# Weight tiles of the first layer 24 bytes further apart, with the areas behind them moved

**Profiler page.** How to read it: one execution, slowest core, us unless ns; L and a number is a source line. 1 busy time by engine, 2 the same in 40 slices (tenths; PEclk the granted TensorE clock), 3 DMA queues, 4 the chain that set the end, 5 groups by cost and what they waited for, 6 DMA issues and landing times.

```text
span 891.4 us, 16965 instructions
## 1 busy us (share of the span) xinstructions
PE 881.1 (99%) x6848; PEld 753.4 (85%) x6848; DVE 544.6 (61%) x747; ACT 364.7 (41%) x594; POOL 269.8 (30%) x304
## 2 busy tenths in 40 slices
PE   8999999999999999999999999999999999999997
PEld 6788888888888888888888888998888999888997
DVE  8678656555555555433645687765778755677422
ACT  4534433333233333334344554444454344455332
POOL 7255422223222231020003344342353332342041
PEclk9999999999999999999999999999999999999999
DMA  9988536635255241023005121125121023120012
GB/s 141 189 147 150 93 48 126 94 70 95 50 90 99 28 72 55 1 72 124 1 1 177 54 71 45 36 63 178 54 71 63 19 71 102 50 73 25 10 45 81
DMA packets 184028, 67.57 MB, mean 76 GB/s; under 512 B 148493, under 2 KB 182414, under 8 KB 183950
## 3 DMA queue, kind: packets, MB, share of 16 engines
q1 hardware_dynamic: 176912, 61.38, 31.0%
q10 hardware_dynamic: 7038, 5.12, 2.5%
HBM read 52.69 MB, written 9.44 MB: 70 GB/s over the span
## 4 chain that ended last, share of the span: by engine, by line
PE 94%; DVE 2%; SPq 1%; ACT 1%; POOL 1%; DMA 1%; issue 1%; ACTq 0%; POOLq 0%
PE banks L965 10%; PE banks L967 10%; PE banks L966 10%; PE banks L862 8%; PE banks L863 7%; PE banks L866 7%; PE banks L846 7%; PE banks L847 7%; PE banks L848 7%; PE banks L1013 5%; PE banks L1019 5%; PE banks L1014 5%; PE banks L765 1%; PE banks L778 1%; PE banks L741 1%; PE banks L788 1%
## 5 line engine op out<-in xcount | busy, mean ns | idle before, releaser
L1544 DVE TENSOR_TENSOR partial<-banks,partial 128x512 f32<-128x512 f32 x144 | 98.5, 690 | 81.5 <-PE banks L967 76.3
L1215 ACT ACTIVATE partial<-banks 128x512 f32<-128x512 f32 x144 | 86.3, 599 | 132.6 <-PE banks L967 128.1
L1406 DVE TENSOR_TENSOR g_lo<-banks,g_hi 128x512 fp32r<-128x512 f32 x94 | 65.1, 692 | 115.7 <-ACT g_hi L1077 115.7
L1077 ACT ACTIVATE g_hi<-banks 128x512 fp32r<-128x512 f32 x94 | 56.4, 600 | 148.6 <-PE banks L866 109.3
L862 PE MATMUL banks<-g_hi,weights 128*128 128x512 f32 x288 | 114.8, 399 | 0.0
L846 PE MATMUL banks<-xT,weights 128*128 128x512 f32 x288 | 112.7, 391 | 1.4 <-DVE weights L411 0.8
L863 PE MATMUL banks<-g_hi,weights 128*128 128x512 f32 x288 | 112.2, 390 | 0.0
L847 PE MATMUL banks<-xT,weights 128*128 128x512 f32 x288 | 112.1, 389 | 0.0
L848 PE MATMUL banks<-xT,weights 128*128 128x512 f32 x288 | 112.1, 389 | 0.0
L965 PE MATMUL banks<-x_parts,factor_slots 128*128 128x512 f32 x264 | 102.8, 390 | 0.1
L967 PE MATMUL banks<-x_parts,factor_slots 128*128 128x512 f32 x264 | 102.7, 389 | 0.0
(11 more groups left out here) (149 smaller groups left out, 1643.3 us busy)
## 6 DMA issues: line engine op xcount, KB each, us to landing
stage<-in_moe_w_a SPq DMA_DIRECT2D x18, 384.0 KB, 3.3
stage<-in_moe_w_b SPq DMA_DIRECT2D x18, 384.0 KB, 3.2
out_raws<-in_moe_w_out SPq DMA_DIRECT2D x36, 192.0 KB, 2.4
rkv<-in_v SPq DMA_DIRECT2D x24, 192.0 KB, 4.4
x_dram<-stage SPq DMA_DIRECT2D x6, 768.0 KB, 3.5
xT<-x_dram SPq DMA_DIRECT2D x6, 768.0 KB, 5.8
xT<-y_pad SPq DMA_DIRECT2D x22, 144.0 KB, 2.8
rkv<-in_k SPq DMA_DIRECT2D x12, 192.0 KB, 3.5
```

The source lines that it names most:

```text
L1544: nc.vector.tensor_tensor(part, round_banks[q % 2][at][:, :], part, ALU.add).then_inc(summed, 1)
```

**Old kernel.**

| | before |
|---|---|
| time, median of 2 runs | 892.6 us (891.93 to 893.26) |
| profiled execution: its own time | 893.15 us |
| profiled execution: span | 891.4 us |
| TensorE matmuls busy | 881.1 us, 99%, 6,848 of them |
| TensorE weight loads busy | 753.4 us, 85% |
| VectorE / ScalarE / GpSimd busy | 544.6 / 364.7 / 269.8 us |
| granted TensorE clock | 1.0 |
| chain of waits: share of TensorE | 94% |

**Computes.**

```python
for t in range(S):                       # r, k, v: (4, 8, 768, 48)
    cur = einsum('bhd,bhe->bhde', u[None] * kt, vt)
    y[:, :, t] = einsum('bhd,bhde->bhe', rt, state + cur)
    state = w[None, :, :, None] * state + einsum('bhd,bhe->bhde', kt, vt)
x = y.transpose(0, 2, 1, 3).reshape(3072, 384)
h = maximum(x @ w_in, 0)                 # w_in: (384, 2048)
x = (h * h) @ w_out                      # first layer: (2048, 384)
return ((x @ w_a) * (x @ w_b)) @ w_out2  # second: (384, 1536) twice, (1536, 384)
```

**Change tried.** The stride of a weight tile becomes `TILE`, 1,542 words (6,168 bytes) in place of 1,536, so `weights` grows by 96 words, or 384 bytes a partition, and `out_parts` with it; the slots in `out_parts` begin at word 216 in place of 120. `LATE_SIZE`, which was rounded up to a multiple of 128 words (5,760), is 5,664 words, so `out_raws`, the last area on the bytes of `rkv`, is 384 bytes shorter, and what follows keeps its address.

```diff
+    TILE = 2 * W1 + 6
-    LATE_SIZE = -(-2 * RKV // P) * P
+    LATE_SIZE = 2 * RKV
     X2_TILES, PRODUCTS_AT = FACTORS, FACTORS * 2 * BT
-    OUT_AT = 120
-    X2_ROOM = -(-PRODUCTS_AT // (2 * W1))
+    OUT_AT = 216
+    X2_ROOM = -(-PRODUCTS_AT // TILE)
...
-        with nc.sbuf_tensor("weights", [P, N1 * 2 * W1], F32R) as weights:
+        with nc.sbuf_tensor("weights", [P, N1 * TILE], F32R) as weights:
             pass
         x2_parts = sb("x2_parts", [P, PRODUCTS_AT], F32R)
         products_raw = sb("products_raw", [P, N2 * HALVES * BT])
-        out_parts = sb("out_parts", [P, N1 * 2 * W1 - PRODUCTS_AT - N2 * HALVES * BT], F32R)
+        out_parts = sb("out_parts", [P, N1 * TILE - PRODUCTS_AT - N2 * HALVES * BT], F32R)
...
         def weight_parts(i):
-            part = lambda o, n: weights[:, i * 2 * W1 + o:i * 2 * W1 + o + n]
+            part = lambda o, n: weights[:, i * TILE + o:i * TILE + o + n]
...
             def up(n, f):
-                to, at = weights, f * 2 * W1
+                to, at = weights, f * TILE
...
             def down(n, f):
-                to, at = weights, f * 2 * W1
+                to, at = weights, f * TILE
```

More of the change, by code:

```diff
@@ L73, in attention_ffn_kernel @@
     assert B == 4 and BT == 512 and H * D == DM and KT == PAIRS - 1
-    LATE_SIZE = -(-2 * RKV // P) * P
+    LATE_SIZE = 2 * RKV
     X2_TILES, PRODUCTS_AT = FACTORS, FACTORS * 2 * BT
-    OUT_AT = 120
-    X2_ROOM = -(-PRODUCTS_AT // (2 * W1))
-    assert LATE_SIZE >= 4 * FACTOR_HALF + 2 * DM and PRODUCTS_AT + N2 * HALVES * BT + OUT_AT + OUT_SLOTS * 2 * DM <= N1 * 2 * W1
+    OUT_AT = 216
+    X2_ROOM = -(-PRODUCTS_AT // TILE)
+    assert LATE_SIZE >= 4 * FACTOR_HALF + 2 * DM and PRODUCTS_AT + N2 * HALVES * BT + OUT_AT + OUT_SLOTS * 2 * DM <= N1 * TILE
     assert ROUNDS == 2 * (N2 // 2) and KT == 3
```

**Estimate beforehand.** The prediction took TensorE's gapless matmuls to bound the kernel where the change acts. Unchanged matmul pace, weight loads within their slack and mostly hidden VectorE work summed to 0 us, so 892.6 us again, range 890.0 to 897.0.

**Outcome.** The kernel now needs 1.5% more time.

The change makes the kernel slower: 906.59 us (906.58 to 906.59, 2 runs) against 892.6 us, ratio 1.0151 with a 95% interval of 1.0134 to 1.0168.

A forecast was written before the change was run, and what follows sets the result against it.

The forecast's parts named there:

- TensorE bounds the kernel without gaps: First layer: matmuls follow each other without a gap, 0.2267 us each; TensorE idle ahead of a weight tile's first use only 0.8 us.
- time can only change if an access costs otherwise at its new address: Whole kernel: no instruction added or removed, lengths, strides inside a tile and waits unchanged; 0 us on the path.
- VectorE's split: Early in the run: 959 ns, 16 times; 10% more, an estimate, would be 1.5 us and mostly hidden.
- the second layer's matmuls of 384 columns keep their pace: Second layer: matmuls reading out_parts, 480 bytes behind a round address, start 0.1733 us apart, so place was taken not to count.
- the rows speak against it for the matmuls: Both layers: profile rows show 0.2267 us per matmul with tiles at other places, so new addresses were to cost 0 us.
- its second piece of evidence: Second layer: 384-column matmuls take 53 ns less for 128 columns less, both paces leaving the same fixed 13 ns.
- The sum of 0 us: Whole path: moved addresses add 0 us, giving 892.6 us again, with about 1 us of scatter.
- a weight load of 186 to 190 ns could grow by 38 ns before TensorE felt it: All weight tiles: the load fits into the 227 ns of a matmul step, leaving 38 ns of slack.
- The way to the other side: First layer: stationary reads at 8-byte offsets stretch loads past their slack; 227 to 238 ns adds 19 us; slower by over 2%: 0.06.

**Why the prediction was wrong.**

The prediction was that moved addresses cost the matmuls nothing: 0 us on the path, 892.6 us again. The main cause of the 14.0 us that were measured, as the runs show it: TensorE's pace depends on how far apart, modulo 256 bytes, the stationary and the moving tile lie in SBUF. The kernel before had the 512-column pairs at distance 0, and ran them every 227 ns. The change put the first layer's 1,728 pairs at 128 + 24 x tile bytes and the 792 pairs of the second layer whose stationary tile is in `factor_slots` at 128, and they start every 232.2 and 232.5 ns. 1,728 x 5.1 + 792 x 5.8 ns, with 0.2 us from the second layer's other slot, are 13.6 us; the kernel took 14.0 us more (906.59 against 892.6 us). With everything that pairs up moved together by 384 bytes, but for that one slot, it took 895.61 us beside 893.14 us for the kernel before; with the areas behind the weights moved by 256 in place of 384 bytes it took 893.0 us; and with TensorE alone on the chip's core, 60 matmuls of 512 columns went from 226.7 to 232.5 ns each when only the stationary tile was moved by 128 bytes.

What held:

- That TensorE bounds the kernel without gaps, and that time can only change if an access costs otherwise at its new address. All the loss is in the pace of matmuls, and the engine's wait for a weight tile went from 0.8 to 0.7 us.
- That writing to tiles that begin at other offsets costs nothing: VectorE's split kept its median of 959 ns.
- That the second layer's matmuls of 384 columns keep their pace: 173.5 ns before and after. The reason given was that their place doesn't count. In fact both their tiles moved and their distance of 32 bytes stayed, so this was luck.

What failed:

- The step "the rows speak against it for the matmuls": the second layer's tiles at other places had the same 0.2267 us, and the prediction took that as proof that place doesn't matter. It had looked at places one by one. All the pairs of 512 columns that it compared lay at the same distance, 0 modulo 256 bytes, so the rows held no sample of 512 columns at another distance. The 384-column matmuls, its second piece of evidence, do lie at another distance, 32 bytes, but say nothing for 512 columns: with TensorE alone 32 bytes left 384 columns at 173.3 ns and slowed 512 columns from 226.7 to 233.3 ns. The sum of 0 us stood on this step; the matmuls cost 13.6 us more.
- The step that a weight load of 186 to 190 ns could grow by 38 ns before TensorE felt it. The recorded load stayed at a median of 188 ns while the steps grew by 5 to 6 ns, so nothing of this slack was used up and TensorE felt it all the same. The slack read from recorded durations was no protection.
- The way to the other side was given as weight loads at 8-byte offsets outgrowing their slack in the first layer, 238 ns and 911.6 us. The size was of the right order, with 906.59 us measured, but the mechanism was not. With the stride undone and only the areas behind the weights moved, each weight tile a multiple of 512 bytes from the first, the kernel still took 905.91 us; a third of the loss is in the second layer; and with TensorE alone 120 bytes, a multiple of 8 and not of 16, ran at 226.7 ns, while 32 and 64 bytes had 233.3 and 233.4. That way got a chance of 0.06 and the range ended at 897.0 us, which the measured time passes, though it stays within the 2% that had 0.91.

The Trainium skill ("SBUF — State Buffer", section "SBUF: two separate sides") says that TensorE never waits on anyone for SBUF. The run of TensorE alone doesn't contradict that for other engines, since none ran. But its own two reads are not free of each other, as 226.7 against 232.5 ns show. The Trainium skill ("TensorE: Matmul & The Clock Gate", section "Step-by-step: what each phase is for") gives TensorE two independent read ports, one for the moving tile and one for the weight load. Whatever the ports are, the measurement decides on the pace: for fp32r matmuls it depends on how the two tiles lie to each other. What in the memory or in the engine collides is not shown by any run.

**What to carry to other kernels.**

Where fp32r matmuls with a new stationary tile each follow each other without a gap, plan the addresses of stationary and moving tiles as pairs: if their pace is good, move both, or move one by a multiple of 256 bytes. A pad ahead of one tensor moves all behind it and can cost 2.6% on every matmul of 512 columns (226.7 to 232.5 ns) in stages that the change doesn't touch. Other data types and narrower stationary tiles than 128 columns were not measured. Before "other addresses have the same pace" is taken as evidence, check whether they differ in the quantity that may count, here the distance and not the place.

**What the runs showed of the hardware that was not expected.**

- The pace isn't a smooth function of the distance. With TensorE alone 0, 16, 120 and 256 bytes gave 226.7 ns, 192 gave 229.0, and 32, 64, 96, 128, 160 and 224 gave 232.5 to 234.1. In the kernel with the longer stride alone, the tile at 120 bytes was also the fastest of the 16, 227.6 ns, and the one at 96 the slowest, 234.2.
- The distance isn't all. After the change weight tile 6 lies at 16 bytes, a fast distance with TensorE alone. Its `down` steps are 227 ns in five of six blocks, but its `up` steps, which follow slow pairs, stay at 233 to 234 ns through the whole group of nine.
- A slow pair doesn't lose the same time at each matmul but goes through a fixed round of steps: 228, 230, 233, 241, 232, 231, 232 ns at 128 bytes. After a change to a fast pair the kernel took three steps to settle in most cases seen in the second layer and nine in one; with TensorE alone and 512 columns it took one at most.
- With 384 columns the effect is smaller: 176.0 ns at 128 bytes against 173.3 ns at 32 and 192.
